# Scale of scores moved into exp, and a reordered attention prologue on one core

## The edit

The scores are taken from unscaled q; the factor 1/8 goes into the exp (scale) and into the shift. In phases 0 to 3 the maxima of two pairs come from one operation (three instead of six), TensorE exchanges partners with a matmul against a permuted identity (`swap`) in place of four VectorE copies, and GpSimd takes three products with a broadcast inverse in place of twelve with a scalar per partition. Phase 4 starts one tick later, the first weight cast one tick later, and in the prologue some operations change places.

```diff
-            SC.append(a if k < 0 else M0 - 3 + (4 * k if k < 8 else 32 + (k - 8) * 121 // 35))
+            SC.append(a if k < 0 else M0 - 2 if k == 0 else M0 - 3 + (4 * k if k < 8 else 32 + (k - 8) * 121 // 35))
-        split_w_at = {M0 + 2 * f - 5: f for f in range(FF)}
+        split_w_at = {M0 + 2 * f - 5 if f else M0 - 4: f for f in range(FF)}
...
+        def both(a, b):
+            c0, w = ITEMS[0][b][2], ITEMS[0][BOTH][2]
+            return a[:, :, 0:2 * w].rearrange("p h (m n) -> p h m n", m=2)[:, :, :, c0:c0 + keys_of(b)]
+        def blocks_of(a, s):
+            return a[:, s, :, :].rearrange("p h (m b) -> p h m b", b=BOTH)
...
+            if kind == "scores" and where in [(2, 0), (3, 0)]:
+                return s_inv, INVERTED(where[0]) - 1
...
             def scores(a):
-                        pe.wait_ge(s_scaled, w + 1)
+                        pe.wait_ge(s_qk[w % N_QK], QK_IN[w])
...
+            def exchange_maxima(a):
+                if a == 0:
+                    pe.wait_ge(s_swap, 4)
+                pe.wait_ge(s_own, ALL_OWN(a))
+                pe.matmul(XMAX(a), swap[1][:], own[:, a % 2, :, :].rearrange("p h n -> p (h n)"),
+                          start=True, stop=True, skip_group_check=True).then_inc(s_xmax, 1)
+            def exchange_sums(a):
+                pe.wait_ge(s_exp, ALL_EXPED(a))
+                pe.matmul(XSUM(a), swap[0][:], rsum[:, a % 2, :, :].rearrange("p h n -> p (h n)"),
+                          start=True, stop=True, skip_group_check=True).then_inc(s_xsum, 1)
...
                     scores(scores_at[t])
-                if t in pv_at:
+                    if early(scores_at[t]):
+                        exchange_maxima(scores_at[t])
+                if t == PRO_PHASES:
+                    times_v(pv_at[t])
+                if t in sums_at and early(sums_at[t]):
+                    exchange_sums(sums_at[t])
+                if t in pv_at and t != PRO_PHASES:
                     times_v(pv_at[t])
...
-                                   bias=shift[:, a % 2, hd, n:n + 1], scale=1.0,
+                                   bias=shift[:, a % 2, hd, n:n + 1], scale=SCALE,
...
             def maxima(a):
+                if early(a):
+                    for n in range(BOTH):
+                        dve.tensor_reduce(blocks_of(own, s)[:, :, :, n], both(bank[:, b0:b0 + 2, :], n), AX.X,
+                                          ALU.max, negate=True).then_inc(s_own, 1)
+                    dve.wait_ge(s_xmax, a + 1)
+                    if a >= 2:
+                        dve.wait_ge(s_exp, ALL_EXPED(a - 2))
+                    dve.scalar_tensor_tensor(out=shift[:, s, :, :], in0=own[:, s, :, :], scalar=SCALE,
+                                             in1=XMAX(a).rearrange("p (h n) -> p h n", h=2), op0=ALU.mult,
+                                             op1=ALU.min).then_inc(s_shift, 1)
+                    return
...
-                    dve.tensor_tensor(other[32 * g:32 * g + 32, s, :, 0:nb], src, src, ALU.min).then_inc(s_other, 1)
+                    dve.tensor_scalar(other[32 * g:32 * g + 32, s, :, 0:nb], src, SCALE, None,
+                                      ALU.mult).then_inc(s_other, 1)
...
             def sums(a):
+                if early(a):
+                    dve.wait_ge(s_xsum, a + 1)
+                    if a >= 2:
+                        dve.wait_ge(s_norm, ALL_NORMED(a - 2))
+                    dve.scalar_tensor_tensor(out=inv[:, s, :, :], in0=rsum[:, s, :, :], scalar=1e-9,
+                                             in1=XSUM(a).rearrange("p (h n) -> p h n", h=2), op0=ALU.add,
+                                             op1=ALU.add).then_inc(s_inv, 1)
+                    dve.wait_ge(s_inv, INVERTED(a) - 1)
+                    dve.reciprocal(inv[:, s, :, :], inv[:, s, :, :]).then_inc(s_inv, 1)
+                    return
...
                     maxima(scores_at[t])
+                if t == PRO_PHASES - 1:
+                    turn(turn_at[t])
                 if t in sums_at:
                     sums(sums_at[t])
-                if t in turn_at:
+                if t in turn_at and t != PRO_PHASES - 1:
                     turn(turn_at[t])
...
-            def scale_q(w):
-                ps, b0, nk = VISITS[w]
-                pool.wait_ge(s_qk[w % N_QK], QK_IN[w])
-                q = qk_sb[w % N_QK][:, 0, 64 * b0:64 * (b0 + 3 * len(ps))]
-                pool.tensor_scalar(q, q, SCALE, 1.0, ALU.mult, ALU.mult).then_inc(s_scaled, 1)
             def normalise(a):
+                if early(a):
+                    for n in range(BOTH):
+                        v_ = both(prob_of(a)[:, :, :], n)
+                        by = blocks_of(inv, s)[:, :, :, n].unsqueeze(3).to_broadcast([P, 2, 2, keys_of(n)])
+                        pool.tensor_tensor(v_, v_, by, ALU.mult).then_inc(s_norm, 1)
+                    return
```

More of the change, by code:

```diff
@@ L129, in build @@
         prob_of = lambda a: prob_early[a - 2] if a in (2, 3) else prob[a % 2]
+        swap = [place(f"swap{i}", [P, P], F32, YT_AT + 8192 + 512 * i) for i in range(2)]
         assert at[0] <= SBUF_TOP
@@ L230, in build @@
                 exps_at.setdefault(SC[a] if early(a) else SC[a] + 1 + hd, []).append((a, hd))
-        scale_at = {SC[FIRST_OF[w - 1]]: w for w in range(N_QK, len(VISITS))}
-        split_w_at = {M0 + 2 * f - 5: f for f in range(FF)}
+        split_w_at = {M0 + 2 * f - 5 if f else M0 - 4: f for f in range(FF)}
         side_base = lambda u: M0 + 2 * FF * (u + 1)
@@ L300, in build @@
         s_qk = [sem(f"s_qk{i}") for i in range(N_QK)]
-        s_scaled = sem("s_scaled")
+        s_swap, s_xmax, s_xsum = sem("s_swap"), sem("s_xmax"), sem("s_xsum")
         s_v = [sem(f"s_v{i}") for i in range(N_V)]
@@ L330, in build @@
         SCORED = lambda a: a + 1
-        OWN = MOVED = {a: sum(NB[:a + 1]) for a in range(PHASES)}
-        OTHER = lambda a: 4 * (a + 1)
+        MOVED = {a: sum(NB[:a + 1]) for a in range(PHASES)}
+        BOTH = 3
+        assert all(bs == (0, 1, 2) for parts in PHASE[:PRO_PHASES] for _, _, _, bs in parts)
+        OWN = counted((a, n) for a in range(PHASES) for n in range(BOTH if early(a) else NB[a]))
+        ALL_OWN = lambda a: OWN[a, (BOTH if early(a) else NB[a]) - 1]
+        OTHER = lambda a: 4 * (a + 1 - PRO_PHASES)
         SHIFTED = lambda a: a + 1
-        EXPED = NORMED = counted((a, hd, n) for a, hd in sorted(k for ks in exps_at.values() for k in ks)
+        EXPED = counted((a, hd, n) for a, hd in sorted(k for ks in exps_at.values() for k in ks)
                                  for n in range(NB[a]))
-        ALL_EXPED = ALL_NORMED = lambda a, hd=1: EXPED[a, hd, NB[a] - 1]
+        ALL_EXPED = lambda a, hd=1: EXPED[a, hd, NB[a] - 1]
+        NORMED = counted((a, n) for a in range(PHASES) for n in range(BOTH if early(a) else 2 * NB[a]))
+        ALL_NORMED = lambda a: NORMED[a, (BOTH if early(a) else 2 * NB[a]) - 1]
+        XMAX = lambda a: bank[:, bank_of["scores", a, 0], 448:448 + 2 * MAX_NB]
+        XSUM = lambda a: bank[:, bank_of["pv", a] if a < 2 else bank_of["scores", a, 0], 480:480 + 2 * MAX_NB]
         INVERTED = lambda a: 2 * a + 2
@@ L974, in maxima @@
                                       ALU.max, negate=True).then_inc(s_own, 1)
-                dve.wait_ge(s_own, OWN[a])
+                dve.wait_ge(s_own, ALL_OWN(a))
                 for g in range(4):
                     src = own[32 * (g ^ 1):32 * (g ^ 1) + 32, s, :, 0:nb]
-                    dve.tensor_tensor(other[32 * g:32 * g + 32, s, :, 0:nb], src, src, ALU.min).then_inc(s_other, 1)
+                    dve.tensor_scalar(other[32 * g:32 * g + 32, s, :, 0:nb], src, SCALE, None,
+                                      ALU.mult).then_inc(s_other, 1)
                 dve.wait_ge(s_other, OTHER(a))
@@ L981, in maxima @@
                     dve.wait_ge(s_exp, ALL_EXPED(a - 2))
-                dve.tensor_tensor(shift[:, s, :, 0:nb], own[:, s, :, 0:nb], other[:, s, :, 0:nb],
-                                  ALU.min).then_inc(s_shift, 1)
+                dve.scalar_tensor_tensor(out=shift[:, s, :, 0:nb], in0=own[:, s, :, 0:nb], scalar=SCALE,
+                                         in1=other[:, s, :, 0:nb], op0=ALU.mult, op1=ALU.min).then_inc(s_shift, 1)
             def sums(a):
                 s, nb = a % 2, NB[a]
+                if early(a):
[8 more added lines that the diff above has]
+                    return
                 dve.wait_ge(s_exp, ALL_EXPED(a))
@@ L1106, in dve_program @@
             dve.memset(quarter, 0.25).then_inc(s_zero, 1)
+            dve.wait_ge(s_diag, DIAG_IDENT)
+            groups = lambda a: a[:].rearrange("p (g a n) -> p g a n", a=2, n=32)
+            for a in range(2):
+                dve.tensor_copy(groups(swap[0])[:, :, a, :], groups(ident)[:, :, 1 - a, :]).then_inc(s_swap, 1)
+                dve.tensor_scalar(groups(swap[1])[:, :, a, :], groups(ident)[:, :, 1 - a, :], SCALE, None,
```

(5 more changed lines are left out.)

## What the kernel has to compute

```python
scores = scale * np.matmul(q, k.transpose(0, 1, 3, 2))      # 4 x 8 heads, 576 tokens, 64 wide; scale = 1/8
scores = np.where(mask, scores, -1000000000.0)              # block_i >= block_j, blocks of 64
attn = np.exp(scores - np.max(scores, axis=-1, keepdims=True))
attn = attn / (np.sum(attn, axis=-1, keepdims=True) + 1e-09)
x = np.matmul(attn, v)                                      # 2304 tokens x 512 after the heads are joined
# then: h = x @ w_in; a quadratic gate; y = g @ w_out; then the soft mixture of experts on y
```

## Baseline

| | before |
|---|---|
| median of 3 runs (lowest to highest) | 661.3 us (660.74 to 662.12) |
| the profiled execution: own time, span in the trace | 663.3 us, 662.0 us |
| busy: PE, DVE, ACT, POOL | 606.5, 438.8, 275.7, 170.7 us |
| PE busy within 0 to 40 us of the span | 15.54 us |
| first feed-forward matmul (L644) starts at | 39.97 us |
| PE before products with v (L620), released by "issue" | 13.9 us in 8 waits |

### Profiler output for the unedited kernel

The page is one execution under the profiler, slowest core; times in us unless marked ns, Lnnn a source line. Parts: engine busy times, 40 slices in busy tenths (PEclk is TensorE's granted clock), DMA queues, the critical chain, the costliest instruction groups (busy, mean ns, idle before and its releaser), DMA issues.

```text
span 662.0 us, 20178 instructions
## 1 busy us (share of the span) xinstructions
PE 606.5 (92%) x8173; PEld 488.5 (74%) x8173; DVE 438.8 (66%) x1288; ACT 275.7 (42%) x913; POOL 170.7 (26%) x385
## 2 busy tenths in 40 slices
PE   2477889999999999999999999999999999999973
PEld 2366778788888888787878878788888988984321
DVE  4848788878778887777676867777785444334223
ACT  5646645454544455333435433353442332230102
POOL 2676351633322333132121313212231000000000
PEclk9999989999999999999999999999999999998998
DMA  8774357695344692346562274642442799686958
GB/s 265 221 230 145 114 172 249 223 329 164 127 160 135 213 276 81 105 128 186 184 228 62 91 220 129 212 164 62 118 148 71 289 429 404 255 325 240 369 225 286
DMA packets 41196, 132.97 MB, mean 201 GB/s; under 512 B 5392, under 2 KB 11536, under 8 KB 39440
## 3 DMA queue, kind: packets, MB, share of 16 engines
q1 hardware_dynamic: 40352, 130.37, 57.6%
q10 hardware_dynamic: 752, 1.31, 0.6%
HBM read 118.55 MB, written 13.11 MB: 199 GB/s over the span
## 4 chain that ended last, share of the span: by engine, by line
PE 83%; DVE 5%; issue 3%; DMA 3%; POOL 2%; ACT 2%; SPq 1%; ACTq 0%; DVEq 0%
PE banks L666 11%; PE banks L644 11%; PE banks L646 10%; PE banks L645 10%; PE banks L667 10%; PE banks L668 10%; PE banks L620 8%; PE banks L600 7%; DMA w_sb<-w 2%; PE banks L737 2%; DVE own L973 1%; POOL prob L1211 1%; PE banks L683 1%; PE banks L724 1%; PE banks L694 1%
## 5 line engine op out<-in xcount | busy, mean ns | idle before, releaser
L1211 POOL TENSOR_SCALAR prob<-prob,inv 128x224 f32<-128x224 f32 (+8 forms) x264 | 128.4, 505 | 319.1 <-DVE inv L998 319.1
L644 PE MATMUL banks<-x_hi,w_hi 128*128 128x384 f32 x384 | 135.4, 353 | 2.9 <-POOL w_lo L1218 1.4
L646 PE MATMUL banks<-x_hi,w_lo 128*128 128x384 f32 x384 | 130.0, 339 | 0.0
L645 PE MATMUL banks<-x_lo,w_hi 128*128 128x384 f32 x384 | 129.6, 338 | 0.1
L1023 DVE SCALAR_TENSOR_TENSOR g_full<-g_a 128x384 f32<-128x384 f32 x96 | 55.6, 579 | 96.4 <-ACT g_a L886 96.1
L666 PE MATMUL banks<-w_hi,g_hi 128*128 128x512 f32 x288 | 117.8, 409 | 0.3 <-DVE y_tok L1048 0.2
L864 ACT ACTIVATE prob<-banks,shift 128x224 f32<-128x224 f32 (+8 forms) x264 | 102.0, 404 | 37.4 <-DVE shift L982 33.5
L886 ACT ACTIVATE g_a<-banks,small 128x384 f32<-128x384 f32 x96 | 55.8, 581 | 140.8 <-PE banks L646 140.8
L668 PE MATMUL banks<-w_hi,g_lo 128*128 128x512 f32 x288 | 114.2, 396 | 0.0
L667 PE MATMUL banks<-w_lo,g_hi 128*128 128x512 f32 x288 | 114.1, 396 | 0.0
L620 PEld LDWEIGHTS banks<-prob_t,v_sb 64*64 64x64 f32 x3328 | 60.0, 139 | 37.2 <-issue 37.1
(11 more groups left out here) (103 smaller groups left out, 615.1 us busy)
## 6 DMA issues: line engine op xcount, KB each, us to landing
w_lo<-w_scr SPq DMA_DIRECT2D x40, 512.0 KB, 3.3
w_hi<-w_scr SPq DMA_DIRECT2D x40, 512.0 KB, 4.8
w_sb<-w SPq DMA_DIRECT2D x7, 2048.0 KB, 12.3
qk_sb<-qk SPq DMA_DIRECT2D x32, 384.0 KB, 5.2
w_sb<-w SPq DMA_DIRECT2D x21, 512.0 KB, 9.1
v_sb<-v SPq DMA_DIRECT2D x48, 192.0 KB, 4.1
v_sb<-v SPq DMA_DIRECT2D x32, 288.0 KB, 4.4
w_raw<-w_mlp SPq DMA_DIRECT2D x16, 512.0 KB, 5.4
```

Of the source, the lines that this page charges most:

```text
L644: pe.matmul(o, wh, xh, start=(c == 0), stop=False)
L645: pe.matmul(o, wh, xl, start=False, stop=False)
L646: mm = pe.matmul(o, wl, xh, start=False, stop=(c == DC - 1))
L1211: pool.tensor_scalar(v_, v_, inv[:, s, hd, n:n + 1], 1.0, ALU.mult, ALU.mult).then_inc(s_norm, 1)
```

## Expected

TensorE was taken to bound the kernel once the feed-forward begins, after a serial prologue. Gains of 3.5 + 2.9 + 1.4 less 1.7 made 6.1 us, plus about 0.4 us from an eased wait: 654.8 us forecast, range 651.5 to 658.3 us.

## On the chip

The kernel now needs 1.2% more time.

The changed kernel takes 668.96 us (median of 4 runs, 665.68 to 671.84) where the kernel before takes 661.22 us (660.74 to 662.12): a ratio of 1.0119, with a 95% interval of 1.0086 to 1.0151. It is slower by 1.2%, where 1% faster was forecast. The profiled execution took 671.84 us.

What follows compares the result with a forecast made beforehand.

Steps and rivals of the forecast that it cites:

- Shorter products, 1.4 us: Prologue, GpSimd: three products of 768 elements take about 2.1 us instead of 3.49 us for twelve, gaining 1.4 us.
- The risk that I had named, broadcast products of 1.5 us each: Strongest opposing case: slow products and in-order TensorE end the prologue some 2 us later, 663.3 us; chance of slower 0.04.
- The gap from the exps to the products shrinks from 4.6 to 1.7 us: Prologue, fourth phase: products no longer wait behind VectorE's maxima for the fifth phase, gaining 2.9 us.
- The fourth phase's exps 3.5 us earlier: Prologue, ScalarE: without q scaling and with the first weight cast moved behind, exps start about 3.5 us before 23.61 us.
- From the end of the products to the feed-forward 6.3 us instead of 4.6 us: Prologue's end: fifth-phase maxima before fourth-phase transposes, and attention products queueing on TensorE, lose 1.7 us.
- A later fifth phase eases an early wait by 0.4 us: TensorE: moving the fifth phase later should ease one of its early waits by about 0.4 us.
- TensorE's steady stretch gives nothing back: After the prologue: TensorE's steady stretch gives back nothing of the 6.1 us gained before it.

## Afterwards

### Why the prediction was wrong

In what follows, the starts of ScalarE's gate operations, one in each of 96 feed-forward steps, serve as marks; the first profile of the changed kernel is that of 671.84 us, the second, from a repetition, that of 666.26 us.

The main cause of the measured outcome, as the profiled executions show it: TensorE ran out of instructions once, behind a burst of 96 small matmuls near 140 us. It stood idle for 3.3 us and then worked at a granted clock of 0.52. That step, from the 17th to the 18th gate, took 12.6 us in the first profile and 11.3 us in the second, instead of 6.8 us: 4.5 to 5.8 us lost. The second profile stood 0.7 us ahead of the kernel before at the mark just before this step and 3.8 us behind it just after. That the stretch is a shortage of instructions is inferred from this: it stood behind the 4033rd recorded TensorE instruction in three profiles; with 28 waits left out it stood behind the 4033rd again, though another matmul now came next; TensorE went on 1.3 to 1.5 us after the end of a 16 KB instruction packet each time; and that packet had started 7.4 to 8.9 us after TensorE passed the instruction 256 earlier, where the profiles without a stop have 1.1 to 4.4 us.

The second half of the answer is why there was no gain to set against it. Point by point:

- *Shorter products, 1.4 us.* Right, and more: three broadcast products took 1.77 us instead of 3.49 us for twelve. The risk that I had named, broadcast products of 1.5 us each, did not come: one took 0.59 us.
- *The gap from the exps to the products shrinks from 4.6 to 1.7 us.* Right: from the end of the last row sum at 25.9 us to 27.41 us it is 1.5 us.
- *The fourth phase's exps 3.5 us earlier.* Mis-sized: they began at 22.24 us instead of 23.61 us, 1.4 us earlier (2.6 us in the second profile). ScalarE still waited 1.88 us for the shift (0.91 us), after the scores of that phase had stopped for 1.48 us (0.49 us) in their middle with no wait to explain it.
- *From the end of the products to the feed-forward 6.3 us instead of 4.6 us.* This step failed. It took 10.1 us in the first profile (29.18 to 39.31 us) and 8.9 us in the second (27.96 to 36.81 us). The fifth phase's maxima, partner moves and shift had taken 2.2 us in the kernel before; in front of the fourth phase's transposes they took 4.4 us, because they now ran beside GpSimd's splitting of weights: four partner moves took 2.43 us, and the same operation 0.75 us in the run with the fifth phase at its old tick, where GpSimd was idle beside it. The Trainium skill states on "SBUF — State Buffer", under who interferes with whom, that VectorE and GpSimd share one pair of ports as an exclusive lock and that an operation with a scalar on VectorE can take it; the trace agrees, 0.61 us for one such move instead of 0.19 us. v came later still, 1.7 us behind the last transpose in the first profile and 0.5 us in the second; with v loaded early the products with it started only 0.2 us earlier than in the second, for the transposes were late too.
- *A later fifth phase eases an early wait by 0.4 us.* Its sign was wrong. Half of its exps now stand behind the first gate, and the next scores wait 2.5 us for them, with a granted clock of about 0.6 for 4 us behind the wait (1.00 before): 7.4 us from the first to the second gate instead of 3.8 us, of which the next step gave 1.6 us back. So the 6.2 us by which the products ended earlier in the first profile had become 1.6 us behind at the 17th gate, and the 7.4 us of the second 0.7 us ahead, before the shortage.
- *TensorE's steady stretch gives nothing back.* This failed too, and it is the step that turned the sign: the shortage above took 4.5 to 5.8 us in that stretch. I looked at waits and busy shares, and not at the supply of instructions.

With the fifth phase put back to its old tick alone, the kernel took 661.78 us, a ratio of 0.9987 (0.9961 to 1.0013): all of the loss went, and its profile had no idle stretch there and a step of 6.4 us. By its marks, the order of the phases itself is worth little by the 17th gate (138.10 us against 137.98 us with the late phase); its packets of instructions came at other times. So this run does not separate the place of the phase from the times of the packets. It had no gain from the prologue either: the feed-forward started at 40.22 us (39.97 us in the kernel before), because the fourth phase's products with v waited until 37.14 us for v, 3 us behind the last transpose.

What stays open is how often the shortage comes in the timed runs. Only one execution of each kernel is profiled. Leaving out 28 waits and holding one load back took the stretch away in the profile (662.68 us for that execution), but the median of ten runs was still 665.23 us, so either other executions ran short or something else costs them about 2 to 3 us. Such stops also come elsewhere: behind the 9921st instruction one of 1.47 us, with one load held back alone, made a step of 10.2 us out of 8.2 us. Nor is it shown why the packet is late. The transfer engines were full (share 1.01) up to the moment when TensorE stopped, but with the fifth phase at its old tick they were as full (1.02 from 136 to 142 us) and the packet was there by 134.3 us; holding back one pair of loads did not isolate it. In the kernel before, 33 more instructions did not bring the shortage about (662.86 us).

### What to carry to other kernels

A gain ahead of a saturated stretch counts only after it has been followed through the operations that now come next: here products that ended 6.2 and 7.4 us earlier left TensorE 1.6 us behind and 0.7 us ahead some 110 us later, through VectorE operations that were slower beside GpSimd's, a late v, and one wait on a moved exp. An idle stretch of TensorE that no semaphore explains, behind a burst of tiny matmuls and with full transfer engines, should be compared with the times of the instruction packets; which matmul it meets can change with every instruction added or left out before it. And waits are not free on an engine: 202 instructions of them, put where it seemed to idle, put the first gate back by 5.5 to 7.6 us.

### What the runs showed of the hardware

- Several of TensorE's unexplained idle stretches lie on a grid of 256 instructions: behind the 4033rd recorded instruction (3.3 us in three profiles, 1.1 us with 28 waits fewer) and behind the 9921st (0.7 to 1.5 us in eight of ten profiles, the kernel before among them), which are 23 x 256 apart. The stop amid the fourth phase's scores was behind the 705th, 13 x 256 before the 4033rd. A packet has 16 KB, which would be 64 bytes for each of 256 instructions. The Trainium skill says on "Runtime: NRT & Kernel Launch", under instruction fetch mechanics, that engines refill in 16 KiB blocks of 256 instructions over a DMA queue of their own and that crossing a block is mostly hidden. The block agrees with the trace; the crossing behind the 4033rd instruction was not hidden, 3.3 us.
- GpSimd's broadcast product took 1.77 us for 768 elements, 2.3 ns each, less than the 2.7 ns (0.69 us for 256) of its two-operand subtraction without a broadcast; the one product of 256 elements took 0.58 us.
- VectorE's one-input partner moves of 32 x 12 elements took 0.61 us each beside GpSimd's two-operand work, and 0.19 us with GpSimd idle, in the run with the fifth phase at its old tick.
